# Feed-forward opening reordered: parts and low halves placed differently, three first-layer steps from unsplit weights, lead of three steps

### What does this kernel compute?

```python
def _moe2_ref(x, w_in, w_out):       # x 1536 x 512, w_in 512 x 2048, w_out 2048 x 512
    h = x @ w_in
    g = h - np.tanh(h)
    return (g @ w_out).astype(np.float32)

def reference(**kwargs):
    ...
    x = _moe_ref(x=x, **moe_kwargs)      # x = c @ slot_out, with 32 slots
    return _moe2_ref(x=x, **moe2_kwargs)
```

### What was edited?

The loops over the first steps are written out on ScalarE and VectorE. `parts(1)` moves directly behind `first_columns(0)`, and its fold behind `first_columns(1)`. Steps 1 to 3 of the first layer use unsplit fp32 weights (`w32`, 64 rows) instead of `wst`; the split of those three tiles, needed again in chunk 1, is made at step 12 (ScalarE) and 11 (VectorE). `hidden` runs three steps ahead until step 9, then five. In steps 1 to 6 ScalarE makes the high half of the step before, from step 8 that of two steps before; VectorE makes `low(J)` ahead of the next step's merge. The folds of parts 2 and 3 come one and two steps after their parts.

```diff
@@ -48,6 +48,7 @@
 NG = 6
 AHEAD = 5
+TURN = 7
...
+    w32 = sb("w32", [P, 3 * P])
...
+        w32_copied = sem("w32_copied")
...
@@ -613,29 +616,26 @@
             hb = (b01[:, 0:512], b01[:, 512:1024], b23[:, 0:512], b23[:, 512:1024])
             ob = (b45[:, 0:512], b45[:, 512:1024], b67[:, 0:512], b67[:, 512:1024])
 
-            def elementwise(J):
+            def square(J):
                 r = J % nb
                 act.wait_ge(h_ready, J + 1)
-                h = hb[bank_of(J)[0]]
                 if J > nb:
                     act.wait_ge(uu_done, J - nb)
                 if J >= nb:
                     act.wait_ge(cp_done, J - (nb - 1))
-                act.activation(sq[:, r], h, ACT.Square).then_inc(sq_done, 1)
-                if J:
-                    act.activation(th[:, r], h, ACT.Tanh)
-                if J == 4:
-                    high(2)
+                act.activation(sq[:, r], hb[bank_of(J)[0]], ACT.Square).then_inc(sq_done, 1)
+
+            def tanh(J):
+                ins = act.activation(th[:, J % nb], hb[bank_of(J)[0]], ACT.Tanh)
+                if J == 0:
+                    ins.then_inc(first_tanh, 1)
+
+            def series_end(J):
                 act.wait_ge(sq_done, J + 1)
-                act.activation(uu[:, r], sq[:, r], ACT.Copy, scale=C5, bias=C3).then_inc(qq_done, 1)
-                if J == 0:
-                    act.activation(th[:, r], h, ACT.Tanh).then_inc(first_tanh, 1)
-                if J == 1:
-                    first_hi(2)
-                    first_hi(3)
-                if J in (2, 4, 9):
-                    split_hi({2: 1, 4: 2, 9: 3}[J])
-                act.activation(mk[:, r], sq[:, r], ACT.Relu, scale=1.0, bias=small[:, 255:256]).then_inc(mk_done, 1)
+                act.activation(uu[:, J % nb], sq[:, J % nb], ACT.Copy, scale=C5, bias=C3).then_inc(qq_done, 1)
+
+            def mask(J):
+                act.activation(mk[:, J % nb], sq[:, J % nb], ACT.Relu, scale=1.0, bias=small[:, 255:256]).then_inc(mk_done, 1)
 
             def high(J):
                 act.wait_ge(g_done, J + 1)
@@ -651,13 +651,21 @@
                         act.wait_ge(mm_done, c * FT + FT)
                     act.activation(ost[:, s], ob[s], ACT.Copy).then_inc(out_a, 1)
 
-            def first_hi(i):
-                act.wait_ge(wp_done, i + 1)
-                act.activation(wst[:, i * P:(i + 1) * P], ob[i][:, 0:P], ACT.Copy).then_inc(wst_hi, 1)
+            def first_hi():
+                act.wait_ge(wp_done, 1)
+                act.activation(wst[:, 0:P], ob[0][:, 0:P], ACT.Copy).then_inc(wst_hi, 1)
+
+            def copy_w(i):
+                act.wait_ge(wp_done, (2, 4, 5)[i - 1])
+                act.activation(w32[:, (i - 1) * P:i * P], ob[i][:, 0:P], ACT.Copy).then_inc(w32_copied, 1)
 
             def split_hi(n):
-                act.wait_ge(wp_done, 4 + n)
+                act.wait_ge(wp_done, (3, 6, 7)[n - 1])
                 act.activation(wst[:, n * 512:(n + 1) * 512], hb[3], ACT.Copy).then_inc(wst_hi, 1)
+
+            def rest_hi():
+                act.wait_ge(w32_copied, 3)
+                act.activation(wst[:, P:512], w32[:, :], ACT.Copy).then_inc(wst_hi, 1)
 
             def copy_part(n):
                 act.wait_ge(part_done, n)
@@ -672,21 +680,51 @@
             act.wait_ge(sot_done, 2)
             act.activation(sot[:, 2:4], b01[:, 512:512 + 2 * P].rearrange("p (k s) -> p k s", k=2),
                            ACT.Copy).then_inc(sot_ready, 1)
-            first_hi(0)
-            first_hi(1)
-            for J in range(STEPS):
+            first_hi()
+            square(0)
+            series_end(0)
+            copy_w(1)
+            tanh(0)
+            mask(0)
+            square(1)
+            tanh(1)
+            series_end(1)
+            copy_w(2)
+            high(0)
+            copy_w(3)
+            mask(1)
+            split_hi(1)
+            square(2)
+            tanh(2)
+            series_end(2)
+            high(1)
+            mask(2)
+            square(3)
+            tanh(3)
+            series_end(3)
+            copy_part(2)
+            high(2)
+            mask(3)
+            for J in range(4, STEPS):
                 c, j = divmod(J, FT)
                 if j == COPY_AT and c:
                     if c > 1:
                         act.wait_ge(out_stored, (c - 1) * 64)
                     copy_out(c - 1)
-                elementwise(J)
-                if J == 1:
-                    high(0)
-                if J >= 3 and J != 4:
+                square(J)
+                tanh(J)
+                if J in (4, 10):
+                    split_hi({4: 2, 10: 3}[J])
+                series_end(J)
+                if J == 12:
+                    rest_hi()
+                if J < TURN:
+                    high(J - 1)
+                mask(J)
+                if J == TURN:
+                    copy_part(3)
+                if J > TURN:
                     high(J - 2)
-                if J in (3, 6):
-                    copy_part(2 if J == 3 else 3)
             for J in range(STEPS - 2, STEPS):
                 high(J)
             act.wait_ge(out_stored, (CHUNKS - 1) * 64)
@@ -930,28 +968,27 @@
                 dve.wait_ge(gh_done, J + 1)
                 dve.tensor_tensor(gl[J % NG], gg[:, J % nb], gh[:, J % NG].bitcast(F32), ALU.subtract).then_inc(gl_done, 1)
 
-            def tanh_and_g(J):
-
-                r = J % nb
-                h = hb[bank_of(J)[0]]
-                if J == 0:
-                    dve.wait_ge(qq_done, 1)
-                    dve.tensor_tensor(uu[:, r], uu[:, r], sq[:, r], ALU.mult).then_inc(first_series, 1)
-                    dve.wait_ge(first_series, 1)
-                    dve.wait_ge(first_tanh, 1)
-                else:
+            def first_series_product():
+
+                dve.wait_ge(qq_done, 1)
+                dve.tensor_tensor(uu[:, 0], uu[:, 0], sq[:, 0], ALU.mult).then_inc(first_series, 1)
+                dve.wait_ge(first_series, 1)
+                dve.wait_ge(first_tanh, 1)
+
+            def series_times_h(J):
+                if J:
                     dve.wait_ge(uu_done, J)
-                dve.scalar_tensor_tensor(gg[:, r], uu[:, r], 1.0, h, ALU.add, ALU.mult).then_inc(tt_done, 1)
+                dve.scalar_tensor_tensor(gg[:, J % nb], uu[:, J % nb], 1.0, hb[bank_of(J)[0]], ALU.add, ALU.mult).then_inc(tt_done, 1)
+
+            def merge(J):
                 dve.wait_ge(mk_done, J + 1)
                 dve.wait_ge(tt_done, J + 1)
                 dve.memset(small[0:1, 254:255], 0.0)
-                dve.copy_predicated(gg[:, r], mk[:, r].bitcast(I32), th[:, r]).then_inc(cp_done, 1)
-                if J == 1:
-                    split_lo(1)
-                if J >= 4:
-                    low(J - 1)
+                dve.copy_predicated(gg[:, J % nb], mk[:, J % nb].bitcast(I32), th[:, J % nb]).then_inc(cp_done, 1)
+
+            def g_of(J):
                 dve.wait_ge(cp_done, J + 1)
-                dve.tensor_tensor(gg[:, r], h, gg[:, r], ALU.subtract).then_inc(g_done, 1)
+                dve.tensor_tensor(gg[:, J % nb], hb[bank_of(J)[0]], gg[:, J % nb], ALU.subtract).then_inc(g_done, 1)
 
             def copy_out(c):
                 for s in (1, 3):
@@ -961,35 +998,62 @@
                         dve.wait_ge(mm_done, c * FT + FT)
                     dve.tensor_copy(ost[:, s], ob[s]).then_inc(out_d, 1)
 
-            def first_lo(i):
-                dve.wait_ge(wst_hi, i + 1)
-                cols = slice(i * P, (i + 1) * P)
-                dve.tensor_tensor(wst[64:P, cols], ob[i][64:P, 0:P], wst[64:P, cols].bitcast(F32),
+            def first_lo():
+                dve.wait_ge(wst_hi, 1)
+                dve.tensor_tensor(wst[64:P, 0:P], ob[0][64:P, 0:P], wst[64:P, 0:P].bitcast(F32),
                                   ALU.subtract).then_inc(wst_lo, 1)
 
             def split_lo(n):
-                dve.wait_ge(wst_hi, 4 + n)
+                dve.wait_ge(wst_hi, 1 + n)
                 cols = slice(n * 512, (n + 1) * 512)
                 dve.tensor_tensor(wst[64:P, cols], hb[3][64:P, :], wst[64:P, cols].bitcast(F32),
                                   ALU.subtract).then_inc(wst_lo, 1)
 
+            def rest_lo():
+                dve.wait_ge(wst_hi, 5)
+                dve.tensor_tensor(wst[64:P, P:512], w32[64:P, :], wst[64:P, P:512].bitcast(F32), ALU.subtract).then_inc(wst_lo, 1)
+
             def copy_part():
                 dve.wait_ge(part_done, 1)
                 dve.tensor_copy(pcs[:, :], hb[3]).then_inc(part_copied, 1)
 
-            first_lo(0)
-            first_lo(1)
-            for J in range(STEPS):
-                tanh_and_g(J)
-                if J == 0:
-                    first_lo(2)
-                    first_lo(3)
-                    copy_part()
-                    low(0)
-                if J in (3, 8):
-                    split_lo(2 if J == 3 else 3)
-                if J in (2, 3):
-                    low(J - 1)
```

(82 more changed lines are left out.)

### What did one profiled run look like?

One profiled execution on the slowest core, in us unless ns is written; L12 is line 12 of the kernel. 1 busy time (PEld: TensorE's weight loads), 2 busy tenths in 40 slices (PEclk: granted clock), 3 DMA queues, 4 the chain that ended last, 5 costly groups with the idle time before them and its releaser, 6 DMA issues.

```text
span 453.8 us, 8752 instructions
## 1 busy us (share of the span) xinstructions
PE 440.0 (97%) x3067; PEld 335.4 (74%) x3067; DVE 343.0 (76%) x717; ACT 355.4 (78%) x654; POOL 163.2 (36%) x244
## 2 busy tenths in 40 slices
PE   8899999999999999999999999889999999999996
PEld 7778777887777878777887434355788888888885
DVE  2767777867867877777766576389999899979991
ACT  6687887987979879788775155198999999989961
POOL 3252461633625434255001010034455455535530
PEclk9999999999999999999999999989999999999999
DMA  8216529256284371752964999930000200020002
GB/s 308 78 36 201 209 52 346 54 145 251 45 290 131 88 308 36 246 178 49 400 243 187 382 417 419 420 125 0 0 3 1 94 0 2 0 93 1 0 2 92
DMA packets 23803, 67.32 MB, mean 148 GB/s; under 512 B 2768, under 2 KB 11856, under 8 KB 18640
## 3 DMA queue, kind: packets, MB, share of 16 engines
q1 hardware_dynamic: 23472, 66.60, 41.0%
q10 hardware_dynamic: 288, 0.16, 0.1%
HBM read 58.10 MB, written 3.15 MB: 135 GB/s over the span
## 4 chain that ended last, share of the span: by engine, by line
PE 90%; DMA 4%; DVE 3%; ACT 1%; issue 1%; SPq 0%; POOL 0%; DVEq 0%; ACTq 0%; POOLq 0%
PE b L1064 15%; PE b L1046 14%; PE b L1265 10%; PE b L1266 10%; PE b L1267 10%; PE b L1032 10%; PE b L1033 7%; DMA ring_b<-in_w 4%; PE b L1183 3%; PE b L1252 2%; PE b L1078 2%; PE b L1015 2%; PE b L1089 2%; PE b L1083 1%; PE b L1291 1%
## 5 line engine op out<-in xcount | busy, mean ns | idle before, releaser
L513 ACT ACTIVATE probs<-b,st 128x768 f32<-128x768 f32 x96 | 94.7, 987 | 23.3 <-DVE st L789 21.9
L478 POOL TENSOR_TENSOR uu<-uu,sq 128x256 f32<-128x256 f32 x94 | 69.2, 757 | 105.0 <-ACT uu L630 105.0
L786 DVE TENSOR_REDUCE st<-b 128x1 f32<-128x768 f32 x96 | 91.3, 951 | 11.9 <-PE b L1033 11.9
L1046 PE MATMUL b<-const,probs 128*128 128x128 f32 x576 | 83.1, 274 | 1.6 <-ACT pt L524 1.6
L1265 PE MATMUL b<-woh,gh 128*128 128x512 f32 x192 | 75.7, 394 | 0.0
L1266 PE MATMUL b<-wol,gh 128*128 128x512 f32 x192 | 75.4, 393 | 0.0
L1032 PE MATMUL b<-kt,qt 96*128 96x384 f32 x192 | 74.5, 388 | 0.5 <-ACT probs L513 0.5
L1046 PEld LDWEIGHTS b<-const,probs 128*128 128x128 f32 x576 | 66.2, 140 | 10.5 <-issue 6.1
L798 DVE COPY pt<-b 128x256 f32<-128x256 f32 x96 | 40.5, 422 | 41.8 <-PE b L1046 25.6
L524 ACT ACTIVATE pt<-b 128x512 f32<-128x512 f32 x96 | 57.2, 596 | 16.9 <-PE b L1064 9.2
L1033 PE MATMUL b<-kt,qt 128*128 128x384 f32 x192 | 65.0, 339 | 0.0
(11 more groups left out here) (132 smaller groups left out, 737.7 us busy)
## 6 DMA issues: line engine op xcount, KB each, us to landing
ring<-in_w SPq DMA_DIRECT2D x16, 1024.0 KB, 9.6
ring_b<-in_w SPq DMA_DIRECT2D x9, 1024.0 KB, 8.3
raw<-in_k SPq DMA_DIRECT2D x16, 384.0 KB, 3.7
raw<-in_q SPq DMA_DIRECT2D x16, 384.0 KB, 4.2
ring_n<-in_w SPq DMA_DIRECT2D x4, 1024.0 KB, 11.6
wo_raw<-in_w_out SPq DMA_DIRECT2D x4, 1024.0 KB, 11.3
win<-in_w_in SPq DMA_DIRECT2D x4, 1024.0 KB, 12.3
ring_x<-in_w SPq DMA_DIRECT2D x3, 1024.0 KB, 9.6
```

The lines of the kernel that those rows point to most:

```text
L478: ins = pool.tensor_tensor(uu[:, r, cols], uu[:, r, cols], sq[:, r, cols], ALU.mult)
L513: act.activation(probs[:, h].rearrange("p (a n) -> p a n", a=2), score[h][:, :].rearrange("p (a n) -> p a n", a=2)[:, :, 0:HALF], ACT.Exp, ...
L786: dve.tensor_reduce(neg, score[h][:, :].rearrange("p (a n) -> p a n", a=2)[:, :, 0:HALF], AX.XY, ALU.max, negate=True).then_inc(max_done, 1)
L1046: ins = pe.transpose(turned(u)[:, t * P:(t + 1) * P], probs[:, h, t * P:(t + 1) * P], ident[:, :])
```

### How long did it take before?

| what | value |
|---|---|
| median of 3 runs | 454.47 us (453.59 to 455.07) |
| the profiled execution | 455.62 us, span 453.8 us |
| PE busy | 440.0 us, 97% of the span |
| ACT busy, DVE busy | 355.4 us (78%), 343.0 us (76%) |
| second-layer matmul, L1265, means over the span | 394 ns |

### What was expected?

TensorE was taken to bound the feed-forward stage from step 1. Of 3.4 us gained at products(1), 1.3 was postponed work and 2.0 could last; the new order's cost and slack left -0.8: 453.7 us, range 452.5 to 455.2.

### Faster or slower?

Change in run time: +1.4%.

| kernel | median us | runs | ratio to before, 95% interval |
|---|---|---|---|
| before | 454.62 (453.59 to 455.07) | 4 | |
| changed | 460.88 (460.70 to 460.98) | 4 | 1.0139 (1.0126 to 1.0151) |

The change costs 6.3 us. The profiled execution took 460.82 us (span 459.0).

What follows compares the result with a forecast made beforehand.

Steps and rivals of the forecast that it cites:

- later nothing waits: After products(6), put at 326.7 us against 327.3 before, no further wait was expected; no time was charged.
- The new order of steps 3 to 6: Steps 3 to 6: the path from high(J) to g of J+2 takes 3.6 us per step, where TensorE needs 2.96.
- The start: Opening: first products within 0.2 us of before, products(1) at 307 instead of 310.4 us; at most 2.0 us lasts.
- The term for the clock: Ahead of products(1): fuller list keeps the clock up, 12 matmuls at 0.23 instead of nine at 0.43, saving 1.7 us.
- The way to the slower side that was named: Turn costs another 1.5 us or clock falls: 455.4 us; no own chance, slower by over 0.3% got 0.12.

Runs made afterwards that it cites:

- the start alone: Kernel before plus early parts(1) and fold, unsplit weights in steps 1 to 3; order from step 2 and lead of four as before: 455.69 us, ratio 1.0012.

### Why was the prediction wrong?

The forecast was 453.7 us, 0.8 us faster, with a range up to 455.2 us. The kernel took 460.9 us, 6.3 us more than before.

- **Main cause of the outcome: the first layer runs only three steps ahead of the products.** Outside steps 1 to 6, ScalarE's list puts the high half of step J+1 behind the whole set of step J+3, so the products of J+1 can't start until h of J+3 has passed through square, tanh, scale and mask and the high and low halves of J+1 are made. That took 4.55 us at step 8 (from the first-layer matmul at 330.72 to the products at 335.27 us), a split of weights included. With a lead of three, h of J+3 is issued just ahead of products(J), and TensorE has one step, some 2.96 us, to fill the time; with four it has two. The lead of three alone in the kernel before cost 4.6 us (459.68 us, ratio 1.0103), with ScalarE waiting 7.3 us for h. Added to a kernel that had only the new start, it took the time from 455.69 to 461.37 us, nearly the whole loss. Going back to four from step 6 inside the changed kernel brought its excess over the kernel before down from 6.3 to 3.8 us (459.03 us, ratio 1.0086 against 1.0139), and the loss from step 6 to step 12 from 4.6 to 1.0 us.
- **The step that failed is "later nothing waits".** The sum was followed up to step 6, where ScalarE turns from making the high half one step behind to two behind, and closed there on the ground that TensorE had never waited later before. At step 6 the time looked near: 326.7 us forecast, 327.74 measured (before 327.12). By step 12 the kernel was 5.2 us behind, 4.6 us of it new, where the forecast had nothing. The absence of waits in the old trace rested on the old lead. The prediction never followed the path from first layer to products with the new lead and ScalarE's old order together, although it had all the durations for it: square, scale, mask and high half on ScalarE and low half on VectorE.
- **The new order of steps 3 to 6 was rightly seen as a cost and sized too low.** The forecast was 3.6 us per step in it; the products of steps 4 and 5 start 4.2 us apart (318.47 and 322.69). One missing part is a wait within VectorE's list: low(5) stands behind the series product of step 6, which waited 1.53 us for GpSimd (3.9 us in five such waits), while the high half that it needed had been there. Ahead of the products of steps 4 to 6 TensorE paused 2.3 us, ahead of those of steps 8 and 10 it paused 2.6 us. That the order carries a loss of its own is shown only together with its surroundings: the changed kernel with the lead of four from step 6 is 3.3 us over the start alone (459.03 and 455.69 us), and it still has the lead of three in steps 1 to 5. The two losses don't add up: 5.7 us for the lead, 3.3 us for the order so measured, and 5.8 us for both.
- **The start was forecast too favourably, and its number came out by luck.** The second step's products were expected at 307 us and came at 306.9. But in that trace the work ahead of the stage had ended 1.0 us earlier than in the trace of before. The forecast let the first products start within 0.2 us of before; counted from the copy of the slots' outputs that precedes the stage they start 1.1 us later (10.29 against 9.20 us), since the early parts wait 0.58 us for their weights' DMA and stand ahead of the first matmul of the first layer. So the gain at the second step was 2.3 us, not 3.3, and at step 6 the kernel was already 1.6 us behind, where the forecast had it 0.6 ahead. Of the start alone nothing is left: the median is 0.5 us above that of before (455.69 against 455.21 us, ratio 1.0012), and from the copy to the products of step 12 its trace has 51.70 us against 51.85.
- **The term for the clock bought almost nothing.** The forecast saved 1.7 us on the first step's matmuls, taking nine of them at 0.43 us; the trace of before has eight so long and four at 0.23, and the measured saving was 1.4 us. The granted clock was 1.00 instead of 0.79, with TensorE busy 7.66 of the 8 us up to 302 us instead of 6.33. But the kernel before does without the slow stretch in about half of its executions: of 27, 13 have a granted clock of 0.999 or 1.000 over the span and a median of 455.0 us, 14 have 0.994 to 0.996 and a median of 455.1 us. The Trainium skill ("TensorE: Matmul & The Clock Gate", the part on the clock gate) says that the gate is throttled by default and that activity releases it. The two traces fit that, but no run shows that the busier list is what kept the clock up here.
- The way to the slower side that was named (the turn costs 1.5 us more, or the clock falls) gave 455.4 us. The turn was 1.0 us later than forecast and the clock did not fall, and this way held nothing for the time after step 6, where 4.6 us were lost.

What stays open: the new order was never run with a lead of four from the first step, so how the loss of the changed kernel divides between order and lead is known only from step 6 on. Nor is it known how the 3.3 us of the order divide between ScalarE's early high half (a wait of 2.2 us for g at step 4) and VectorE's list; low(J) ahead of the series product of J+1 was not tried.

### What carries over to other kernels?

How far a producer runs ahead must be set by the path that goes once around: here from the first-layer matmul through every instruction that stands in front of the needed one in each in-order list, 4.1 us, or 4.4 to 4.6 us in steps that also split weights, against the work the bottleneck engine has in between, 2.96 us for each step of lead beyond two. That an engine doesn't wait in the old trace says nothing once the lead or an order changes; walk one full round of the new steady order as well as the opening. When a piece of work is postponed on one engine (here a fold), look for who on another engine has it ahead of urgent work in its list: moving a fold by one step cost 3 us of ScalarE's time, and the kernel 3 us (458.77 against 455.69 us). When work is moved forward, look at what it then waits for, and compare two traces from the last event before the change, not from the start of the span.

### What did the hardware show?

Some of VectorE's operations with two operands from SBUF took about half as long again, or more, while GpSimd's series ran. In the changed kernel, GpSimd:

```profile
325.15 1.89 POOL L481 TENSOR_TENSOR uu<-uu,sq 128x256 f32<-128x256 f32 x2 [0.68 <-ACT uu L635]
327.77 1.44 POOL L481 TENSOR_TENSOR uu<-uu,sq 128x256 f32<-128x256 f32 x2 [0.73 <-ACT uu L635]
```

and VectorE beside it:

```profile
325.33 1.18 DVE L987 COPY_PREDICATED gg<-mk,th 128x512 f32<-128x512 int32 x1
326.40 1.20 DVE L969 TENSOR_TENSOR gl_a<-gg,gh 128x512 fp32r<-128x512 f32 x1
...
331.72 0.76 DVE L987 COPY_PREDICATED gg<-mk,th 128x512 f32<-128x512 int32 x1
```

The merge took 1.18 us beside GpSimd and 0.76 alone (at 331.72 GpSimd was idle), the low half 1.20 where it takes 0.69 at 329.70, and GpSimd's own pair 1.89 instead of 1.44. The Trainium skill ("SBUF — State Buffer", section Terms) says that the two engines arbitrate for a port pair, held for a full instruction, and that the loser is blocked for that time. The trace agrees in that both get longer here; whether one stood blocked can't be seen in these durations. Not every overlap does it to both: at 322.47 us a merge took 0.75 us while GpSimd's pair from 322.56 us took 1.91. No experiment here took this contention away, so its share of the loss is not known.
